# A mixing and gating network on one core: the prologue in phases, and the token weights split on GpSimd alone

### Which function is being tuned?

```python
def _attn_ref(q, k, v, mem_k, mem_v):        # 8 heads of 64; chunks of 32 queries, 16 keys left, 8 right, 8 memory keys
    ...
        scores = scale * np.matmul(q_c, k_full.transpose(0, 1, 3, 2))
        scores = scores - np.max(scores, axis=-1, keepdims=True)
        a = np.exp(scores)
        a = a / (np.sum(a, axis=-1, keepdims=True) + 1e-09)
        out[:, :, c_start:c_end] = np.matmul(a, v_full)

def _moe_ref(x, w_theta, w_tok_r, w_tok_i, w_ch):
    theta = x @ w_theta
    cos_t, sin_t = (np.cos(theta), np.sin(theta))
    zr = x * cos_t
    zi = x * sin_t
    yr = np.einsum('ts,bsd->btd', w_tok_r, zr)
    yi = np.einsum('ts,bsd->btd', w_tok_i, zi)
    y = yr + yi
    u = x + y
    return (u + np.maximum(u @ w_ch, 0.0)).astype(np.float32)

def _moe2_ref(x, w_in, g_ln, w_sg, b_sg, w_out):
    h = x @ w_in                              # 1024 wide, then gelu
    ...
    v_s = np.einsum('ts,bsd->btd', w_sg, v_n) + b_sg[None, :, None]
    gated = u * v_s
    return (x + gated @ w_out).astype(np.float32)
```

### What does the change do?

The prologue becomes two phases, and regions 4 to 9 a transition.

- First phase: softmax to angle and reduced angle for tiles 0 to 5, without sines, z or mixing. Tile 6's softmax and transposed x go with it.
- Second phase: sine, cosine, z and its parts of tiles 0 to 5, and with each tile its slices of four regions at once, in four PSUM banks (two of them the values' banks). x of the first six tiles is kept in the room of z_l; tiles 0 to 6 transpose x in bank 6 and not in the bank of the transposed probabilities.
- Regions 4 to 7 have the pieces of tiles 7 to 11 between their matmuls; regions 8 and 9 take the last tile of their batch at their end. From region 10 on TensorE's order is the one of before.
- GpSimd issues 8 loads of weight pieces at once, and then makes both parts of all 18 token pieces, with nothing between them. VectorE makes xT_l of tiles 0 to 6, GpSimd of the others. ScalarE rounds the four pieces of the angle weights, which GpSimd did.
- The subtraction that ends the rounding of the turns goes from VectorE to ScalarE (two ACT operations in a row).
- The mixed regions add x in place: u_o has four buffers, into which x is loaded, and xT_r is gone.

```diff
@@ -274,6 +266,19 @@
         S_BANK, V_BANK, T_BANK, H_BANK, U_BANK = 0, 2, 4, 5, 6
+        def u_bank(R):
+            return (6, 7, 2, 3)[R] if R < 4 else U_BANK + R % 2
+        LAST_X = TILES
+        def x_bank(n):
+            return U_BANK if n <= LAST_X else T_BANK
+        def x_of(n):
+            return x_first[:, n, 0:DM] if n < TILES else a_x[:, n % 2, :]
...
@@ -316,49 +321,67 @@
                 b, r = R // REGIONS, R % REGIONS
                 c, t = r // 2, r % 2
                 sp.wait_ge(xT_stored, 16 * (b * TILES + (t + 1) * (TILES // 2)))
-                if R >= 2:
-                    sp.wait_ge(u_ready[R % 2], R // 2)
-                sp.dma_start(xT_r[:, R % 2, :], xT_dram[b, :, c, t * TH:(t + 1) * TH]).then_inc(xTr_loaded[R % 2], 16)
+                if R >= 4:
...
@@ -405,29 +429,23 @@
                     m = n - 4 - THETAS
                     if m < 0:
                         pool.wait_ge(theta_split, n - 3)
-                    elif by_pool(m):
...
+            def split_token_piece(m):
+                n = THETAS + m
+                _, _, h, l, cols = PIECES[n]
                 pool.wait_ge(gate_loaded[n % 4], 16 * (n // 4 + 1))
-                nc.gpsimd.tensor_scalar(h[:, cols], stage_of(n), 1.0, None, ALU.mult).then_inc(done, 1)
...
@@ -441,29 +459,21 @@
                     .then_inc(w_split, 1)
             def split_xT(n):
+                pool.wait_ge(xTh_ready, n + 1)
                 pool.wait_ge(xTf_ready, n + 1)
-                pool.wait_ge(xTh_ready, n + 1)
-                if n:
-                    pool.wait_ge(theta_ready, n)
+                pool.wait_ge(theta_ready, n)
                 nc.gpsimd.tensor_tensor(xT_l[:, :, :], xT_f[:, :, :], hi(xT_h[:, :, :]), ALU.subtract)\
                     .then_inc(xT_split, 1)
-            for n in range(4):
+            for n in range(8):
                 load_gate_piece(n)
-            for n in range(THETAS):
-                round_gate_piece(n, theta_hi)
-                load_gate_piece(n + 4) if n + 4 < 7 else None
-            for n in range(NT):
+            for m in range(GATE - THETAS):
+                split_token_piece(m)
+                if THETAS + m + 4 < GATE:
+                    load_gate_piece(THETAS + m + 4)
+            for n in range(LAST_X + 1, NT):
                 split_xT(n)
-                if n < TILES:
-                    for m in range(n * TOK_PIECES, (n + 1) * TOK_PIECES):
-                        round_gate_piece(THETAS + m, tok_hi)
-                        if by_pool(m):
-                            split_token_piece(m)
-                        if THETAS + m + 3 < GATE:
-                            load_gate_piece(THETAS + m + 3)
-                if n == TILES + 1:
+                if n == LAST_X + 2:
                     load_piece(GATE)
                     load_piece(GATE + 1)
...
@@ -500,9 +510,9 @@
             def transposes(n):
                 pe.wait_ge(probs_ready, n + 1)
-                if n:
-                    pe.wait_ge(xTh_ready, n)
+                if n > LAST_X + 1:
+                    pe.wait_ge(xTf_ready, n)
                 for pair in range(PAIRS):
                     last = nc.tensor.transpose(ps[:, T_BANK, pair * P:(pair + 1) * P], a_p[:, pair * P:(pair + 1) * P],
                                                ident[:, :])
@@ -525,8 +535,11 @@
             def transpose_x(n):
                 pe.wait_ge(x_ready, n + 1)
+                if 0 < n <= LAST_X:
+                    pe.wait_ge(xTf_ready, n)
                 for c in range(DC):
-                    last = nc.tensor.transpose(ps[:, T_BANK, c * P:(c + 1) * P], a_x[:, n % 2, c * P:(c + 1) * P],
+                    last = nc.tensor.transpose(ps[:, x_bank(n), c * P:(c + 1) * P], x_of(n)[:, c * P:(c + 1) * P],
                                                ident[:, :])
                 last.then_inc(xps_ready, 1)
...
-            def mix_tile(r, i):
+            def mix_tile(R, i):
+                r = R % REGIONS
                 c, t = r // 2, r % 2
                 for s in (2 * i, 2 * i + 1):
-                    o = ps[:, U_BANK + r % 2, 0:TH]
...
                     nc.tensor.matmul(o, z_h[:, s, d], tk_l[:, w], start=False, stop=False)
                     last = nc.tensor.matmul(o, z_l[:, s, d], tk_h[:, w], start=False, stop=(s == 2 * TILES - 1))
-                return last
+                if i == TILES - 1:
+                    last.then_inc(mix_ready, 1)
+                elif r == REGIONS - 1:
+                    last.then_inc(z_used, 1)
+            def mix_first(i):
+                pe.wait_ge(tok_split, (i + 1) * TOK_PIECES)
+                pe.wait_ge(z_split, i + 1)
+                for R in range(4):
+                    mix_tile(R, i)
+            def region_bank(R):
+                pe.wait_ge(u_ready, R - 3 if R < 6 else R - 1)
             pe.wait_ge(ident_ready, 2)
             scores(0)
-            for n in range(TILES + 2):
+            transposes(0)
+            scores(1)
+            values(0)
+            transposes(1)
+            transpose_x(0)
+            scores(2)
+            values(1)
+            pe.wait_ge(theta_split, THETAS)
+            theta(0)
+            for n in range(2, TILES):
                 transposes(n)
+                transpose_x(n - 1)
                 scores(n + 1)
                 values(n)
-                if n == 1:
-                    pe.wait_ge(theta_split, THETAS)
-                if n:
-                    theta(n - 1)
-                transpose_x(n)
-                if n >= 2:
-                    i = n - 2
-                    m = (i + 1) * TOK_PIECES - 1
-                    pe.wait_ge(tok_low_pool, pool_lows(m))
-                    pe.wait_ge(tok_low_dve, dve_lows(m))
-                    pe.wait_ge(z_split, i + 1)
-                    for r in range(2):
-                        last = mix_tile(r, i)
-                        if i == TILES - 1:
-                            last.then_inc(mix_ready, 1)
-            for R in range(2, NR):
+                theta(n - 1)
+            transposes(TILES)
+            transpose_x(TILES - 1)
+            scores(TILES + 1)
+            values(TILES)
+            theta(TILES - 1)
+            transpose_x(TILES)
+            pe.wait_ge(xTf_ready, LAST_X + 1)
+            pe.wait_ge(x_ready, LAST_X + 1)
+            mix_first(0)
+            theta(TILES)
+            for i in range(1, TILES):
+                mix_first(i)
+            for R in range(4, REGIONS):
+                region_bank(R)
+                for i in range(TILES):
+                    mix_tile(R, i)
+                    if i % 2:
+                        point = (R - 4) * (TILES // 2) + i // 2
+                        n = LAST_X + 1 + point // 2
+                        if n < 2 * TILES and point % 2 == 0:
+                            transposes(n)
+                            scores(n + 1)
+                        elif n < 2 * TILES:
+                            if n == LAST_X + 1:
+                                pe.wait_ge(u_ready, 4)
+                            values(n)
+                            if n > LAST_X + 1:
+                                theta(n - 1)
+                            transpose_x(n)
+            theta(2 * TILES - 1)
+            region_bank(REGIONS)
...
@@ -777,8 +850,6 @@
                 th = ps[:, H_BANK, :]
                 turns, rest = zf[:, 2 * i + 1, :], zf[:, 2 * i, :]
-                dve.wait_ge(turns_raw, n + 1)
-                nc.vector.tensor_scalar(turns, turns, ROUND, None, ALU.subtract).then_inc(turns_ready, 1)
                 dve.wait_ge(turns_ready, n + 1)
                 nc.vector.scalar_tensor_tensor(out=rest, in0=turns, scalar=-PI_A, in1=th,
                                                op0=ALU.mult, op1=ALU.add).then_inc(rest_a, 1)
...
@@ -802,36 +873,89 @@
                 nc.vector.tensor_tensor(z_l[:, 2 * i:2 * i + 2, :], zf[:, 2 * i:2 * i + 2, :],
                                         hi(z_h[:, 2 * i:2 * i + 2, :]), ALU.subtract).then_inc(z_split, 1)
+            def split_xT(n):
+                dve.wait_ge(xTh_ready, n + 1)
+                dve.wait_ge(xTf_ready, n + 1)
+                if n:
+                    dve.wait_ge(theta_ready, n)
+                nc.vector.tensor_tensor(xT_l[:, :, :], xT_f[:, :, :], hi(xT_h[:, :, :]), ALU.subtract)\
+                    .then_inc(xT_split, 1)
             def take_u(R):
                 dve.wait_ge(mix_ready, R + 1)
-                dve.wait_ge(xTr_loaded[R % 2], 16 * (R // 2 + 1))
-                if R >= 2:
-                    dve.wait_ge(u_stored[R % 2], 16 * (R // 2))
...
+                    .then_inc(u_ready, 1)
+            soften(0)
             split_theta_piece(0)
             split_theta_piece(1)
-            soften(0)
             split_theta_piece(2)
+            soften(1)
+            normalise(0)
             split_theta_piece(3)
-            for n in range(TILES + 2):
-                if n >= 2:
```

(245 more changed lines are left out.)

42 lines of the change are left out of this document (14 added, 28 removed).

### What did one profiled run look like?

How to read it: one execution, slowest core, us unless ns; L and a number is a source line. 1 busy time by engine, 2 the same in 40 slices (tenths; PEclk the granted TensorE clock), 3 DMA queues, 4 the chain that set the end, 5 groups by cost and what they waited for, 6 DMA issues and landing times.

```text
span 785.1 us, 15890 instructions
## 1 busy us (share of the span) xinstructions
PE 722.5 (92%) x6720; PEld 674.9 (86%) x6720; DVE 385.7 (49%) x685; ACT 286.1 (36%) x451; POOL 125.1 (16%) x133
## 2 busy tenths in 40 slices
PE   0565776999999999999999999999999999999998
PEld 0454565899898998999999899999999899998998
DVE  1355675455645474556227725546254543546153
ACT  0255555564465454645124421123230231213210
POOL 4566541010010100110144100002000010001000
PEclk9968887999999999999999999999999999999999
DMA  6645535540755156311654400210001200100002
GB/s 255 203 136 179 174 96 168 171 136 29 261 160 170 34 195 217 97 43 56 232 164 111 134 1 1 78 60 26 1 12 69 80 0 0 50 30 0 0 0 80
DMA packets 38539, 76.69 MB, mean 98 GB/s; under 512 B 3664, under 2 KB 28240, under 8 KB 37968
## 3 DMA queue, kind: packets, MB, share of 16 engines
q1 hardware_dynamic: 35280, 65.35, 25.2%
q0 software_dynamic: 3200, 10.49, 4.4%
HBM read 56.95 MB, written 18.87 MB: 97 GB/s over the span
## 4 chain that ended last, share of the span: by engine, by line
PE 79%; POOL 6%; DVE 5%; ACT 4%; issue 3%; DMA 2%; SPq 1%; DVEq 0%; ACTq 0%; POOLq 0%
PE ps L619 15%; PE ps L617 15%; PE ps L618 15%; PE ps L552 7%; PE ps L554 7%; PE ps L553 7%; POOL tok_h L417 3%; PE ps L541 3%; PE ps L543 2%; PE ps L542 2%; PE ps L521 2%; PE ps L529 1%; PE ps L497 1%; DMA w_stage<-in_theta 1%; DMA xT_r<-xT_dram 1%
## 5 line engine op out<-in xcount | busy, mean ns | idle before, releaser
L552 PE MATMUL ps<-tok_h,z_h 128*128 128x384 f32 x384 | 133.8, 348 | 5.2 <-DVE u_o L811 2.9
L554 PE MATMUL ps<-tok_h,z_l 128*128 128x384 f32 x384 | 130.3, 339 | 0.0
L553 PE MATMUL ps<-tok_l,z_h 128*128 128x384 f32 x384 | 129.6, 338 | 0.0
L552 PEld LDWEIGHTS ps<-tok_h,z_h 128*128 128x128 f32 x384 | 72.8, 190 | 8.8 <-issue 3.3
L553 PEld LDWEIGHTS ps<-tok_l,z_h 128*128 128x128 f32 x384 | 73.0, 190 | 0.7
L554 PEld LDWEIGHTS ps<-tok_h,z_l 128*128 128x128 f32 x384 | 72.9, 190 | 0.0
L449 POOL TENSOR_TENSOR xT_l<-xT_f,xT_h 128x512 fp32r<-128x512 f32 x24 | 30.8, 1284 | 255.5 <-ACT xT_h L1011 250.5
L942 DVE SCALAR_TENSOR_TENSOR gt<-ps,g_ln,b_sg 128x384 f32<-128x384 f32 x32 | 19.8, 618 | 95.0 <-PE ps L619 95.0
L619 PE MATMUL ps<-sg_h,v_l 128*128 128x384 f32 x192 | 64.1, 334 | 0.0
L618 PE MATMUL ps<-sg_l,v_h 128*128 128x384 f32 x192 | 64.1, 334 | 0.0
L617 PE MATMUL ps<-sg_h,v_h 128*128 128x384 f32 x192 | 64.1, 334 | 0.0
(11 more groups left out here) (110 smaller groups left out, 1599.1 us busy)
## 6 DMA issues: line engine op xcount, KB each, us to landing
a_qk<-in_qk SPq DMA_DIRECT2D x24, 768.0 KB, 4.8
a_v<-in_v SPq DMA_DIRECT2D x24, 520.0 KB, 4.7
xT_dram<-xT_f SPq DMA_DIRECT2D x24, 256.0 KB, 2.5
xT_r<-xT_dram SPq DMA_DIRECT2D x32, 192.0 KB, 3.5
uT_dram<-u_o SPq DMA_DIRECT2D x32, 192.0 KB, 3.0
u_f<-uT_dram SPq DMA_DIRECT2D x4, 1536.0 KB, 6.6
out<-o_s SPq DMA_DIRECT2D x32, 192.0 KB, 1.9
w_stage<-in_tok POOLq DMA_DIRECT2D x10, 256.0 KB, 3.1
```

What stands on the lines that cost most here:

```text
L552: nc.tensor.matmul(o, z_h[:, s, d], tk_h[:, w], start=(s == 0), stop=False)
L553: nc.tensor.matmul(o, z_h[:, s, d], tk_l[:, w], start=False, stop=False)
L554: last = nc.tensor.matmul(o, z_l[:, s, d], tk_h[:, w], start=False, stop=(s == 2 * TILES - 1))
```

### How fast was the old version?

| | before |
|---|---|
| median of 3 runs | 786.91 us |
| the profiled execution | 786.9 us |
| its span | 785.1 us |
| mean granted clock of TensorE | 0.972 |
| PE busy | 722.5 us (92%) |
| DVE busy | 385.7 us (49%) |
| ACT busy | 286.1 us (36%) |
| POOL busy | 125.1 us (16%) |

### What did the forecast say?

The prediction took the other engines' round, not TensorE, to bound the kernel until 132.7 us. Region 4 starting 45 us earlier, less about 7 us given back in regions 4 to 7, nets 38 us: 749 us, range 733 to 769.

### Did it help?

The edit saved 3.4% of the run time.

The changed kernel takes 760.02 us (757.3 to 761.09, 4 runs) against 786.72 us before: ratio 0.9656, 95% interval 0.9627 to 0.9685. It is faster by 26.7 us; 38 were forecast. The profiled execution took 761.09 us, its span is 759.3 us.

The account below looks back on a forecast made before the run.

Parts of the forecast that it names:

- The waiting round: Up to 132.7 us: TensorE waits on the others' 15.3 us round, with GpSimd's token pieces ahead of xT_l; 78 us lost.
- The round of the first phase: First phase: VectorE's softmax, normalising, reduction and xT_l, plus a wait on the angle product, estimated at 8 us a round.
- The first phase's angles: First phase: six angles, begun near 20 us, would end near 65 us.
- its way to the slower side: First phase without mixing: clock stays 1.2 GHz, rounds keep 15 us, region 10 some 18 us later, 805 us; slower: chance 0.05.
- The second phase: After the angles: first z some 5 us, four regions and seventh angle 28 us, so region 4 starts near 98 us.
- GpSimd's 18 pieces: GpSimd's token pieces: about 3.4 us each, some 62 us in all, done before they are wanted.
- The rounds of regions 4 to 7: Regions 4 to 7: ScalarE's chain through the sines makes rounds some 11.5 us where TensorE needs 10; about 7 us given back.
- Behind region 10: From region 10 on: nothing changes, so the net gain of 38 us stays.

### Why was the prediction right, and where it missed?

The forecast was 749 us (733 to 769); measured were 760.0 against 786.7.

**What the gain rests on.** The main cause is that the low part of the transposed x (xT_l), which the angle product waits for, leaves GpSimd's queue. Moved alone to VectorE in the kernel before, it gives 20.0 us of the 26.7 (766.8 against 786.8 us). All the GpSimd work together, moved alone, gives 19.8. The phases alone, with xT_l still between the token pieces, make the kernel 9.0 us slower (796.0 against 787.0); on top of the GpSimd part they give 7 us more. "Token weights alone on GpSimd" contributes nothing measurable: with VectorE making two of three low parts again, the changed kernel takes 757.3 us, ratio 0.9642 (0.9615 to 0.9669) against 0.9656 (0.9627 to 0.9685).

**The waiting round: right, its loop not seen whole.** The prediction read that a tile's round of 15.3 us held GpSimd's token pieces ahead of xT_l, and counted on its removal. What it did not say is that this is a loop: GpSimd waits for x (49.1 us in seven waits in the kernel before), VectorE waits for GpSimd's pieces (37.5 us in twelve), and x waits for VectorE. With the phases alone both waits are there (37.7 and 46.2 us) and rounds are still 14.5 us. Taking just the low parts from VectorE in the kernel before, with 15 us more work for GpSimd, gains 11.4 us.

**The round of the first phase: estimated at 8 us, measured 10.0.** This is the first mis-sized term. The sum named no figure for the angle product and no clock for it. In the profiled execution the rest of a round took 4.7 us, so 8 us left the product 3.3, near what it takes at full clock. Its twelve matmuls took 4.7 us at a granted clock of 0.64 (49.7 to 54.4 us), and in one execution of a kernel whose first phase has the same instructions they took 3.1 us at 1.00, and that round lasted 7.6 us. With two of three token low parts back on VectorE, and so more work in its queue, rounds were 8.6 us in an execution where five of the six products took 3.0 to 3.1 us. The clock is most of the difference; a smaller part is VectorE's own operations beside GpSimd, as xT_l took 1.09 to 1.74 us in four of the seven tiles instead of 0.68. The first phase's angles ended at 73.4 us instead of 65. The lower level itself, 1.2 GHz, the prediction named only in its way to the slower side; it came about in part, and rounds did not keep their 15 us.

**The second phase: right.** It started 2.4 us behind the angles, at 75.8 us, where 5 were forecast. Four regions and the seventh angle took 29.7 us (28 forecast) with TensorE busy throughout, at a granted clock of 0.94; in an execution where that clock was 1.00 the same work took 28.1. Region 4 began at 105.5 us instead of 98. With two regions at once TensorE waited for z (5.8 us), region 3 was complete 8.0 us later, and the kernel took 770.8 us, 11 us more than with four. GpSimd's 18 pieces took 68 us (19.5 to 87.3) and not 62, and still ended before they were wanted: z of the last of the six tiles was rounded at 95.9 us.

**The rounds of regions 4 to 7: right as far as they go; what follows them was left out.** Forecast were a lead of 45 us at region 4 and 7 us of it given back; measured are a lead of 37.5 us (143 to 105.5) and 11 us given back, which leaves the 26.5 of region 10. Up to 167 us, in the rounds that have a tile's pieces between the matmuls, TensorE is idle for 7.1 us, as forecast, though a round is 11.95 us and not 11.5. The rest lies behind 167 us, mostly in regions 8 and 9, for which the sum had no term: 2.4 us idle, and some 1.6 us (an estimate from 23.0 us busy at a granted clock of 0.93). TensorE's largest wait in the rounds is the one for the copy of the probabilities, which stands behind reduction, table load and sines: 5.4 us. With the copy ahead of the sines it vanished and the copies came 10.8 us apart, but a wait of 6.3 us for x came in its place, and over regions 4 to 9 TensorE's idle time fell only from 9.5 to 8.3 us. The kernel took 756.3 us, with an interval that overlaps that of the changed kernel. So this chain is one of at least two; that the other is VectorE's order is likely and was not tried.

**Behind region 10: right.** The 26.5 us gained there are the 26.7 us of the result.

### What carries over to other kernels?

When two engines with in-order queues wait for each other's work in one round, look for the loop in the chain of waits and take the short operation that closes it (here 1.3 us on GpSimd) out of the long queue; that alone gave three quarters of the gain, and the reordering around it lost time as long as the loop stood. A phase that takes the big matmuls away from the waiting ones needs enough of them behind it: four regions at once kept TensorE full, two did not. Cost the matmuls of a stage that leaves TensorE partly idle at both levels of its clock: here the same twelve took 3.1 or 4.6 us from one tile to the next, and the round 7.6 or 9.4 us.

### What did the runs show of the hardware?

**GpSimd's and VectorE's operations delay each other, and which of them pays changes with the order.** xT_l on VectorE, float32 from two SBUF tiles, in the changed kernel:

```profile
L882 DVE TENSOR_TENSOR xT_l<-xT_f,xT_h x7: 677/1089/1741, 20.4 to 77.7; 128x512 fp32r<-128x512 f32 x7
```

and in the kernel before with xT_l alone moved, where GpSimd was idle beside six of the seven (minimum, median, maximum in ns):

```profile
L812 DVE TENSOR_TENSOR xT_l<-xT_f,xT_h x7: 682/684/793, 26.4 to 99.8; 128x512 fp32r<-128x512 f32 x7
```

GpSimd's low part in that kernel:

```profile
L422 POOL TENSOR_TENSOR tok_l<-w_stage,tok_h x3: 1262/1908/1914, 22.1 to 66.0; 128x512 fp32r<-128x512 f32 x3
```

Two meetings, start us and us, the first in the changed kernel, the second in the one with xT_l alone moved:

```profile
47.82 1.32 POOL L442 TENSOR_TENSOR tok_l<-u_stage,tok_h 128x512 fp32r<-128x512 f32 x1
47.94 1.74 DVE L882 TENSOR_TENSOR xT_l<-xT_f,xT_h 128x512 fp32r<-128x512 f32 x1
...
52.45 1.23 DVE L797 TENSOR_TENSOR zf<-zf,a_x 128x1024 f32<-128x1024 f32 x1 [1.45 <-ACT zf L1039]
52.90 1.91 POOL L422 TENSOR_TENSOR tok_l<-w_stage,tok_h 128x512 fp32r<-128x512 f32 x1
```

In the first GpSimd's operation began before and kept its 1.3 us, and VectorE's xT_l took 1.74 us instead of 0.68. In the second VectorE's z product began before and kept its 1.23 us, and GpSimd's low part took 1.91 us instead of 1.26. Beside GpSimd's rounding of a piece xT_l took between 0.68 and 1.09 us. The Trainium skill, page "SBUF — State Buffer", section "Who interferes with whom", says that a VectorE instruction with two SBUF inputs contends with a GpSimd instruction that reads SBUF, that the shared ports are locked exclusively, and that the order of issue decides who blocks. These two meetings agree with it. This is the likely reason why giving GpSimd all low parts did not shorten the rounds (13.2 against 12.7 us); that was not tried by itself.

**One program, two clock histories.** Three of the four runs of the changed kernel had a mean granted clock of 0.984 and 759.1 to 761.1 us, one had 0.993 and 757.3 us. In the profiled run of the kernel with the copy ahead of the sines, whose first two phases are unchanged, the sum of region 0 came at 96.4 us instead of 102.4. So some microseconds of difference between two single profiles of such a kernel are mostly the clock, and stretches have to be compared, not ends. The windows of that run around two successive angle products (after the length: PE, PEld, DVE, ACT, POOL, PEclk, DMA share, GB/s):

```profile
48.10:51.20 3.10, 3.09 (x14) 2.53 (x15) 2.46 (x6) 0.64 (x2) 2.74 (x3) 1.00 0.94 277
55.70:60.30 4.60, 4.59 (x14) 3.63 (x15) 2.52 (x6) 0.63 (x1) 4.16 (x4) 0.63 0.83 283
```

The same twelve matmuls, one tile apart: 3.1 us at full clock, 4.6 us at 0.63.
